# Layer 2's second product as seven block products on column halves, with three banks for h

### Which function is being tuned?

```python
x = attn_out.transpose(0, 2, 1, 3).reshape(3072, 384)
x = _moe_ref(x, w_in1, w_out1)
# layer 2, _moe2_ref: w_in is 384 x 2048, w_out is 2048 x 384
h = x @ w_in
g = np.where(h > 0.0, h, 1.0 * (np.exp(np.minimum(h, 0.0)) - 1.0))
return g @ w_out
```

### What was edited?

In layer 2, a unit's second product treats the first two 128-row blocks of the output as a 2x2 block product: two blocks of weights on either side (A11, A12, A21, A22; the unit's two inner blocks) with two halves of 256 tokens (B11 to B22). Seven block products of 256 columns, on sums and differences of the blocks (S1 to S4 of the weights, T1 to T4 of g), take the place of eight. The third output block is still computed directly, by six matmuls of 512 columns. GpSimd makes the weight forms and splits them, with twelve operations on 128 columns for each block of w_out. VectorE makes the forms of g; ScalarE makes the high parts of g and of its forms, VectorE the low parts. The products are added up over the units in five banks, which VectorE and ScalarE combine at the end of a group. h uses three banks in turn, one tile each, so that h and y together fill the eight. The input of layer 2 is loaded and split in pieces of 512 columns.

```diff
+        x2_raw = [x_pad[0][:, j, KT, :] for j in range(2)]
+        forms = x_pad[1][:, :, KT, :]
+        shared_sums = w_raw[0][:, 0:GROUP]
+        with ExitStack() as banks_of_layer_1:
+            h_ps = banks_of_layer_1.enter_context(nc.psum_tensor("h_ps", [128, 2, 512], f32))
+            a_ps = banks_of_layer_1.enter_context(nc.psum_tensor("a_ps", [128, 2, 512], f32))
+            y_ps = banks_of_layer_1.enter_context(nc.psum_tensor("y_ps", [128, KT + 1, 512], f32))
+        h2_ps = ctx.enter_context(nc.psum_tensor("h2_ps", [128, 3, 512], f32))
+        y2_ps = ctx.enter_context(nc.psum_tensor("y2_ps", [128, 5, 512], f32))
         y_banks, extra_bank = y_ps[:, 0:KT, :], y_ps[:, KT, :]
+        BANK_15, BANK_26, BANK_37, BANK_3RD, BANK_4 = 1, 2, 3, 4, 0
...
+        def h2_bank(V, t):
+            return h2_ps[:, (2 * (V - ALL) + t + 2) % 3, :]
...
+        def wout_A10(n):
+            return wout_hi[:, 2 * n, 128:256], wout_lo[:, 2 * n, 128:256]
...
+            def weight_forms(raw, n):
+                block = lambda o, t: raw[:, t, o * 128:(o + 1) * 128]
+                places = [wout_A10(n), (wout_forms_hi[:, n, 0, :], wout_forms_lo[:, n, 0, :]),
+                          (wout_forms_hi[:, n, 2, :], wout_forms_lo[:, n, 2, :]),
+                          (wout_forms_hi[:, n, 1, :], wout_forms_lo[:, n, 1, :])]
+                sums = [(block(1, 0), block(1, 1), ALU.add), (weight_form[:, :], block(0, 0), ALU.subtract),
+                        (block(0, 1), weight_form[:, :], ALU.subtract), (block(0, 0), block(1, 0), ALU.subtract)]
+                for i, ((hi, lo), (a, b_, op)) in enumerate(zip(places, sums)):
+                    done = 1 + 12 * n + 3 * i
+                    pool.wait_ge(weight_form_step, done)
+                    pool.tensor_tensor(weight_form[:, :], a, b_, op).then_inc(weight_form_step, 1)
+                    pool.wait_ge(weight_form_step, done + 1)
+                    pool.tensor_copy(hi, weight_form[:, :]).then_inc(weight_form_step, 1)
+                    pool.wait_ge(weight_form_step, done + 2)
+                    m = pool.tensor_tensor(lo, weight_form[:, :], hi.bitcast(f32), ALU.subtract)
+                    if i < len(sums) - 1:
+                        m.then_inc(weight_form_step, 1)
+                return m
             for j in range(N_W1, N_W1 + len(W2_ORDER)):
                 raw, hi, lo = w_views(j)
+                kind, n = w_block(j)
                 pool.wait_ge(w_hi_done, j + 1)
-                pool.tensor_tensor(lo, raw, hi.bitcast(f32), ALU.subtract).then_inc(w2_done, 1)
+                m = pool.tensor_tensor(lo, raw, hi.bitcast(f32), ALU.subtract)
+                if kind == OUT:
+                    m.then_inc(weight_form_step, 1)
+                    pool.wait_ge(attn_ps, N_ITEMS)
+                    m = weight_forms(raw, n)
+                m.then_inc(w2_done, 1)
...
+            def first_product_2(V):
+                unit, x = V % UNITS, V // UNITS % 2
+                if unit == 0:
+                    pe.wait_ge(x2_done, KT * ((V - ALL) // UNITS + 1))
+                if V < ALL + UNITS:
+                    w_ready(pe, 1, IN, unit)
+                for t in range(2):
+                    slot = 2 * (V - ALL) + t
+                    if slot == 0:
+                        pe.wait_ge(x_done, N_ITEMS)
+                    elif slot == 1:
+                        pe.wait_ge(h_free, ALL)
+                    elif slot >= 3:
+                        pe.wait_ge(h2_free, slot - 2)
+                    cols = slice((2 * unit + t) * 128, (2 * unit + t + 1) * 128)
+                    product(h2_bank(V, t), [(win_hi[:, kt, cols], win_lo[:, kt, cols], x_hi[x][:, kt, :], x_lo[x][:, kt, :])
+                                            for kt in range(KT)]).then_inc(h2_done, 1)
...
+            def second_product_2(W):
+                (g, unit), i = divmod(W - ALL, UNITS), W % 2
+                pe.wait_ge(plain_split, W - ALL + 1)
+                pe.wait_ge(form_split, W - ALL + 1)
+                if W < ALL + UNITS:
+                    w_ready(pe, 1, OUT, unit)
+                halves = [[t[:, k, c * HALF_GROUP:(c + 1) * HALF_GROUP] for t in (g_hi[i], g_lo[i])]
+                          for k in range(2) for c in range(2)]
+                T1, T3, T2, T4 = [[t[:, k, :] for t in (form_hi[i], form_lo[i])] for k in range(FORMS)]
+                B11, _, B21, B22 = halves
+                A11, A12 = [[w[:, 2 * unit + k, 0:128] for w in (wout_hi, wout_lo)] for k in range(2)]
+                A22, S1 = [w[:, 2 * unit + 1, 128:256] for w in (wout_hi, wout_lo)], wout_A10(unit)
+                S2, S3, S4 = [[w[:, unit, k, :] for w in (wout_forms_hi, wout_forms_lo)] for k in range(FORMS - 1)]
+                def part(bank, half, a, b_):
+                    cols = slice(half * HALF_GROUP, (half + 1) * HALF_GROUP)
+                    for j, (w, x) in enumerate(((a[0], b_[0]), (a[0], b_[1]), (a[1], b_[0]))):
+                        m = nc.tensor.matmul(y2_ps[:, bank, cols], w, x, start=unit == 0 and j == 0 and half == 0,
+                                             stop=unit == UNITS - 1 and j == 2, skip_group_check=True)
+                    if unit == UNITS - 1 and (half == 1 or bank == BANK_4):
+                        m.then_inc(y_bank, 1)
+                first_here = unit == 0 and g > 0
+                if W == ALL:
+                    pe.wait_ge(y_free, GROUPS)
+                if first_here:
+                    pe.wait_ge(shared_done, g)
+                part(BANK_15, 0, A11, B11)
+                part(BANK_15, 1, S1, T1)
+                if first_here:
+                    pe.wait_ge(sum_done, 5 * g - 4)
+                part(BANK_26, 0, A12, B21)
+                part(BANK_26, 1, S2, T2)
+                if first_here:
+                    pe.wait_ge(sum_done, 5 * g - 2)
+                part(BANK_37, 0, S4, B22)
+                part(BANK_37, 1, S3, T3)
+                if first_here:
+                    pe.wait_ge(sum_done, 5 * g - 1)
+                part(BANK_4, 0, A22, T4)
+                if first_here:
+                    pe.wait_ge(third_done, g)
+                for t in range(2):
+                    w_hi, w_lo = [w[:, 2 * unit + t, 256:384] for w in (wout_hi, wout_lo)]
+                    for j, (a, b_) in enumerate(((w_hi, g_hi[i]), (w_hi, g_lo[i]), (w_lo, g_hi[i]))):
+                        m = nc.tensor.matmul(y2_ps[:, BANK_3RD, :], a, b_[:, t, :], start=unit == 0 and t == 0 and j == 0,
+                                             stop=unit == UNITS - 1 and t == 1 and j == 2, skip_group_check=True)
+                m.then_inc(y_bank if unit == UNITS - 1 else y_unit, 1)
...
+            def exponential(V):
+                if V < ALL + 2:
+                    act.wait_ge(g_split, V - 1)
                 else:
-                    act.dma_start(out[:, :, g * GROUP:(g + 1) * GROUP], y_sb).then_inc(out_stored, 16)
+                    act.wait_ge(plain_split, V - ALL - 1)
+                for t in range(2):
+                    act.wait_ge(h2_done, 2 * (V - ALL) + t + 1)
+                    act.activation(T[V % 2][:, t, :], h2_bank(V, t), ACT.Exp).then_inc(e_done, 1)
+            def plain_hi(V):
+                act.wait_ge(h2_free, 2 * (V - ALL) + 2)
+                second_done(act, V - 2)
+                act.activation(g_hi[V % 2][:, :, :], T[V % 2], ACT.Copy).then_inc(plain_hi_done, 1)
+            def forms_hi(V):
+                act.wait_ge(form_done, V - ALL + 1)
+                act.activation(form_hi[V % 2].rearrange("p (i k) c -> p i (k c)", i=2), forms, ACT.Copy)\
+                   .then_inc(form_hi_done, 1)
...
             def elu(V):
-                i = V % 2
-                dve.wait_ge(e_done, V - ALL + 1)
+                i, n = V % 2, V - ALL
+                dve.wait_ge(e_done, 2 * n + 2)
                 dve.tensor_scalar(T[i], T[i], 1.0, -1.0, ALU.min, ALU.add).then_inc(elu_step, 1)
-                dve.wait_ge(elu_step, V - ALL + 1)
-                dve.tensor_tensor(T[i], h_bank(V)[:, 0:2, :], T[i], ALU.max).then_inc(g_done, 1)
-                split_g(V)
+                dve.wait_ge(elu_step, n + 1)
+                for t in range(2):
+                    dve.tensor_tensor(T[i][:, t, :], h2_bank(V, t), T[i][:, t, :], ALU.max).then_inc(h2_free, 1)
+            def make_forms(V):
+                n = V - ALL
+                B = T[V % 2].rearrange("p k (c n) -> p k c n", c=2)
+                T1_T3, T2, T4 = (forms[:, 0, :].rearrange("p (f n) -> p f n", f=2), forms[:, 1, 0:HALF_GROUP],
+                                 forms[:, 1, HALF_GROUP:])
+                dve.wait_ge(h2_free, 2 * n + 2)
+                if n > 0:
+                    dve.wait_ge(form_hi_done, n)
+                dve.tensor_tensor(T1_T3, B[:, :, 1, :], B[:, 0, :, :], ALU.subtract).then_inc(form_step, 1)
+                dve.wait_ge(form_step, 2 * n + 1)
```

(106 more changed lines are left out.)

162 lines of the change are left out of this document (86 added, 76 removed).

### What did one profiled run look like?

One profiled execution on the slowest core, in us unless ns is written; L12 is line 12 of the kernel. 1 busy time (PEld: TensorE's weight loads), 2 busy tenths in 40 slices (PEclk: granted clock), 3 DMA queues, 4 the chain that ended last, 5 costly groups with the idle time before them and its releaser, 6 DMA issues.

```text
span 860.0 us, 14255 instructions
## 1 busy us (share of the span) xinstructions
PE 854.4 (99%) x6249; PEld 708.1 (82%) x6249; DVE 498.4 (58%) x563; ACT 380.2 (44%) x402; POOL 171.0 (20%) x113
## 2 busy tenths in 40 slices
PE   9999999999999999999999999999999999999998
PEld 7888888888888888888888888888888888888886
DVE  8897766555666655653369454454454554554443
ACT  6787665576656557656697211121121121120211
POOL 3752344332334422200237200000000000000000
PEclk9999999999999999999999999999999999999999
DMA  8532441222232122202224110110110000100101
GB/s 311 206 118 109 154 148 58 63 90 63 65 105 97 55 63 90 65 1 82 92 74 131 54 37 1 38 37 0 37 37 1 37 1 1 37 0 1 37 1 37
DMA packets 20065, 56.62 MB, mean 66 GB/s; under 512 B 2976, under 2 KB 5280, under 8 KB 20000
## 3 DMA queue, kind: packets, MB, share of 16 engines
q1 hardware_dynamic: 14832, 44.87, 15.4%
q10 hardware_dynamic: 5168, 10.82, 3.6%
HBM read 44.28 MB, written 9.44 MB: 62 GB/s over the span
## 4 chain that ended last, share of the span: by engine, by line
PE 99%; ACT 0%; issue 0%; DVE 0%; POOL 0%; POOLq 0%
PE y_ps L870 46%; PE h_ps L813 34%; PE a_ps L813 11%; PE a_ps L670 2%; PE a_ps L647 1%; PE a_ps L660 1%; PE y_ps L677 1%; PE h_ps L635 1%; PE y_ps L813 1%; PE h_ps L690 0%; PE a_ps L702 0%; PE y_ps L702 0%; PE a_ps L718 0%; PE y_ps L718 0%; PE y_ps L723 0%; PE a_ps L723 0%
## 5 line engine op out<-in xcount | busy, mean ns | idle before, releaser
L813 PE MATMUL h_ps<-x_split,win_hi 128*128 128x512 f32 (+1 forms) x864 | 265.8, 389 | 0.1
L870 PE MATMUL y_ps<-g_hi,wout_hi 128*128 128x512 f32 x576 | 224.1, 389 | 0.0
L870 PE MATMUL y_ps<-g_lo,wout_hi 128*128 128x512 f32 x576 | 224.1, 389 | 0.0
L870 PE MATMUL y_ps<-g_hi,wout_lo 128*128 128x512 f32 x576 | 224.0, 389 | 0.0
L813 PEld LDWEIGHTS h_ps<-x_split,win_hi 128*128 128x128 f32 x864 | 159.8, 188 | 33.2 <-DVE x_split L1178 0.2
L813 PE MATMUL h_ps<-x_split,win_lo 128*128 128x512 f32 (+1 forms) x432 | 166.8, 386 | 0.0
L1235 DVE TENSOR_TENSOR g_lo<-mid,g_hi 128x1024 fp32r<-128x1024 f32 x96 | 145.9, 1520 | 3.3
L1242 DVE TENSOR_TENSOR mid<-mid 128x1024 f32<-128x1024 f32 x48 | 60.2, 1255 | 143.4 <-ACT mid L993 143.4
L870 PEld LDWEIGHTS y_ps<-g_hi,wout_lo 128*128 128x128 f32 x576 | 108.1, 188 | 22.5
L870 PEld LDWEIGHTS y_ps<-g_lo,wout_hi 128*128 128x128 f32 x576 | 108.1, 188 | 22.4
L870 PEld LDWEIGHTS y_ps<-g_hi,wout_hi 128*128 128x128 f32 x576 | 108.1, 188 | 22.4
(11 more groups left out here) (135 smaller groups left out, 808.6 us busy)
## 6 DMA issues: line engine op xcount, KB each, us to landing
att<-in_att SPq DMA_DIRECT2D x20, 584.0 KB, 4.8
att<-in_att SPq DMA_DIRECT2D x20, 512.0 KB, 3.7
w_raw<-in_w_in SPq DMA_DIRECT2D x16, 384.0 KB, 5.6
w_raw<-in_w_out SPq DMA_DIRECT2D x16, 384.0 KB, 3.1
x_dram<-mid ACTq DMA_DIRECT2D x6, 768.0 KB, 3.3
att<-x_dram SPq DMA_DIRECT2D x6, 768.0 KB, 4.4
out<-mid ACTq DMA_DIRECT2D x5, 768.0 KB, 3.8
mid<-in_first_T SPq DMA_DIRECT2D x2, 512.0 KB, 5.5
```

The lines of the kernel that those rows point to most:

```text
L813: m = nc.tensor.matmul(ps, a, b_, start=n == 0, stop=n == len(terms) - 1)
L870: m = nc.tensor.matmul(y_ps[:, o, :], a, b_, start=unit == 0 and t == 0 and j == 0, stop=unit == UNITS - 1 and t == 1 and j == 2, skip_gro ...
```

### How long did it take before?

| | |
|---|---|
| time, median of 3 runs | 862.1 us (861.81 to 864.03) |
| profiled execution, span | 860.0 us |
| TensorE (PE) busy | 854.4 us, 99% |
| weight loads (PEld) busy | 708.1 us, 82% |
| VectorE (DVE) busy | 498.4 us, 58% |
| ScalarE (ACT) busy | 380.2 us, 44% |
| GpSimd (POOL) busy | 171.0 us, 20% |
| chain that ended last | PE 99%; second product (L870) into y_ps 46% |

### What happened to the run time?

Slower: a run takes 1.9% more time than it did.

The changed kernel takes 877.9 us (877.0 to 882.7, 4 runs), the kernel before 862.0 us; the ratio is 1.0193, with a 95% interval of 1.0165 to 1.0221. It is slower by 16 us, where 9 us less were forecast. The profiled execution spans 876.6 us (before 860.0).

A forecast was written before the change was run, and what follows sets the result against it. TensorE was taken as the bound, its time the number of matmuls times their spacing. Second products were to save 9.6 us, with 1 us allowed for late weight buffers: 853.3 us predicted, range 851.3 to 858.0.

The forecast's parts named there:

- The saving itself: Layer 2's second products: 21 x 0.120 + 6 x 0.227 = 3.88 us, 0.20 us less; times 48 units, 9.6 us.
- the third that the prediction names: Second products: fixed cost of the short matmuls takes about a third of what the one dropped block product in eight is worth.
- 1 more for lateness: Weight buffers come 2 to 3 us late; three banks of h mostly absorb it, 1 us allowed for the rest.
- The step that failed first: TensorE's time is the number of matmuls times their spacing; only second products were repriced, from 4.08 to 3.88 us.
- The step that failed second: GpSimd's twelve 128-column operations per weight block: 0.4 us each, some 5 us in all, falling behind by about 8 us.
- the strongest way to the other side: GpSimd's operations cost 0.8 us each; TensorE starves 14 us around layer 2's start: about 866 us; chance of slower 0.06.
- VectorE at 79 us and ScalarE at 42 to 44 per 100: Work added off the path, per unit: VectorE estimated at 6.4 us of a period near 8; ScalarE has room.
- three banks of h are enough: The three banks of h should mostly absorb weight buffers that come 2 to 3 us late.
- a group's sums hide under the next first product: At the end of a group, its drains were said to hide under the next first product.

### Why was the prediction wrong?

**The saving itself was sized right.** The step: a 256-column matmul costs 0.120 us, read from an early product of the kernel before, so that a second product takes 3.88 us in place of 4.08. With the tiles back at their old addresses it takes 3.90: 21 at 0.120 and six at 0.230 us, the first of these a little slow behind the short ones. Over 48 units that saves 8.6 us, where 9.6 were forecast. The fixed cost of short matmuls takes more of the block product that is gone than the third that the prediction names: by its own figures 0.14 of 0.34 us, two fifths. And its terms, 862.1 less 9.6 and 1 more for lateness, make 853.5 and not 853.3 us; neither slip matters beside what follows.

**The step that failed first: only the second products of layer 2 were given a new price, and all other matmuls were taken to keep their 0.227 us.** The main cause of the result is that they did not. The diff moves three small tiles in front of the large ones, and the split inputs, which every first product streams, no longer start at a multiple of 128 bytes but 96 past one. Their 18 matmuls then take 4.20 us in place of 4.08, in both layers, so that layer 1, untouched by the change, pays too; its second products, behind them, take 4.11 to 4.12. With the small tiles put behind the large ones, and nothing else changed, the kernel took 865.9 us in place of 877.9: 12.0 us. The kernel before, with its inputs moved by 32 bytes, went from 862.4 to 874.9 us; with only the tiles behind the inputs moved, it stayed at 862.2. Why the start of the inputs matters is open. This was in the diff, ahead of the result, but no row of the profile before could price it.

The Trainium skill, in "SBUF — State Buffer", section "Operand start alignment", asks of an operand's start only a multiple of its element size, and says that this is about legality and not speed. The runs agree that such a start is legal, and add that it is not free.

**The step that failed second: GpSimd's twelve small operations were priced at 0.4 us each, and their lateness was left to slack.** The prediction had them at some 5 us a block, left weight buffers 2 to 3 us late, and allowed 1 us for what the three banks of h do not absorb. The 96 operations take 62.0 us (the sum of their groups), 0.65 us each and 7.8 a block, and ScalarE waits up to 5.6 us for a block. What was named as the strongest way to the other side, buffers late, ScalarE waiting in its order, TensorE starved, is what happened, at a smaller price. That it named about 866 us, and that the kernel takes 865.9 with its tiles back in place, is in part luck: it put 14 us on the forms, and they cost 7.5. With the forms left out the kernel at its old addresses took 858.4 us in place of 865.9: 7.5 us. With the same forms made earlier, at units where GpSimd had little or nothing to do, it took 859.9 us, though eight operations were done twice. So most of the cost is in the heap of work on few units, not in the work.

Each operation is longer because of what runs beside it. The changed kernel's timeline, GpSimd with VectorE idle, GpSimd beside VectorE, and VectorE:

```profile
476.42 0.46 POOL L702 TENSOR_TENSOR weight_form<-w_raw 128x128 f32<-128x128 f32 x1
476.95 0.29 POOL L704 CAST wout_hi<-weight_form 128x128 fp32r<-128x128 f32 x1
```

```profile
462.19 1.17 POOL L704 CAST wout_hi<-weight_form 128x128 fp32r<-128x128 f32 x1
463.43 1.32 POOL L706 TENSOR_TENSOR wout_lo<-weight_form,wout_hi 128x128 fp32r<-128x128 f32 x1
```

```profile
459.59 2.22 DVE L1411 CAST g_hi<-mid 128x1024 fp32r<-128x1024 f32 x1
461.85 1.36 DVE L1413 TENSOR_TENSOR g_lo<-mid,g_hi 128x1024 fp32r<-128x1024 f32 x1
...
464.46 0.84 DVE L1411 CAST g_hi<-mid 128x1024 fp32r<-128x1024 f32 x1
```

With VectorE idle a subtraction of GpSimd takes 0.46 us and a cast 0.29; beside VectorE's operations up to 1.32 and 1.17. At 0.46 and 0.29 a block's eight additions and subtractions and four casts would take 4.8 us, 0.40 each: the forecast had the price of the operations alone, and what it left out is VectorE. VectorE's cast of 1,024 columns takes 2.22 us beside GpSimd and 0.69 alone in the kernel before. The Trainium skill, in "SBUF — State Buffer", section "Who interferes with whom", says that VectorE's casts in the fast modes and its operations with two inputs in SBUF share a port pair with GpSimd, and that the one that starts second is blocked until the first ends. The traces agree as far as they go: GpSimd's cast that starts at 462.19, 0.34 us after VectorE's subtraction, ends at 463.36, 0.15 us after it, and takes 1.17 us in place of 0.29. The 0.4 us had been scaled from operations of 768 columns, which lose less to this: 2.2 us in the mean, and 1.83 with VectorE idle. That a short operation is hit harder because it can wait a whole VectorE operation out fits these rows and was not tried by itself.

**What was right.** In the steady part nothing waits: VectorE at 79 us and ScalarE at 42 to 44 per 100 leave TensorE at 100.00, three banks of h are enough, and a group's sums hide under the next first product. The last group's have none to hide under.

**The sum, and the steps put at nothing.** From 862.0: second products -8.6, addresses +12.0, forms +7.5. The rest is +5.0 to reach 877.9, and the prediction had no term for it. With the forms left out, 4.2 of it are to be seen: the change brings layer 2's input in three pieces, the first matmul of the layer waits 2.3 us for the third, and the matmuls behind it run at low clock. While the forms are late this wait is covered by theirs, so the two shares hold for this order of taking things away and do not stand apart in the changed kernel's own trace. The last 0.8 us are the end: from the start of the last matmul it takes 4.3 us in place of 3.5, with the last group's sums still to be made.

With the small tiles behind the large ones and ten of the form operations in GpSimd's idle units the kernel takes 859.9 us, and with the input also three units earlier 858.7; both are about 0.3% below the kernel before, and not to be told from each other. What still lies between 858.7 and the 853.4 us of the matmuls alone is some 4 us of waits around the turn of the layers in that kernel's trace, the 0.8 us at the end, and a small rest.

### What carries over to other kernels?

When a diff reorders or adds tiles, compare the addresses in the compiled program: here the inputs that matmuls of 512 float32 columns stream cost 1.4% of the kernel's time when they started off a multiple of 128 bytes, and tiles of a few bytes cost nothing behind the large ones. Work that is "off the path" is safe only if its engine has time at that place, not on average: add it up by unit, with the operations that run beside it, and put it where the engine was idle. Many small operations are to be priced beside what runs with them: here 0.40 us alone was 0.65 in the mean.

### What did the runs show of the hardware that was not expected?

- The start of the float32 inputs that first products stream: at a multiple of 128 bytes, 512 columns repeat every 0.227 us; 32 bytes off, every matmul on them takes 0.233, a unit of 36 takes 8.30 us in place of 8.16, and the kernel 12 us more; 64 bytes off a unit takes 8.27 us and the kernel 8 us more. Matmuls of 256 columns that stream tiles 96 bytes off kept their 0.12 us.
- At 64 bytes off, the slow matmuls are also the first ten of the next product, which streams tiles that did not move; and with all tiles in place the first long matmuls behind the short ones are slow too (six in 1.38 us, 0.230 each). A common cause was not shown.
- A wait of TensorE of 2.2 to 2.3 us cost about 1.7 us again: after it the granted clock is 0.66 to 0.67 over 5 us, a mix of the levels of 1.2 and 2.4 GHz, and a product that waits for nothing takes 5.73 to 5.81 us in place of 4.08. Behind waits of 1.10 and 1.73 us a product took 0.1 us more (4.21 for 4.08, 4.22 for 4.12), at a granted clock of 1.00.
